# A fused attention and two-layer mixture kernel: attention beats and the low parts of q and k placed otherwise in the first token tile

**Profile.** How to read it: one execution, slowest core, us unless ns; L and a number is a source line. 1 busy time by engine, 2 the same in 40 slices (tenths; PEclk the granted TensorE clock), 3 DMA queues, 4 the chain that set the end, 5 groups by cost and what they waited for, 6 DMA issues and landing times.

```text
span 1042.4 us, 18026 instructions
## 1 busy us (share of the span) xinstructions
PE 1028.9 (99%) x5807; PEld 892.2 (86%) x5808; DVE 646.3 (62%) x1929; ACT 474.6 (46%) x980; POOL 118.2 (11%) x122
## 2 busy tenths in 40 slices
PE   9899999999999999999999999999999999999998
PEld 5698988888898898988888788988889889889896
DVE  7887777777876777755768654545535445536422
ACT  8766565565665556544454233323323223233211
POOL 0000000200200020020102011111121111211211
PEclk9999999999999999999999999999999999999999
DMA  7667545635643242133465434432524425423312
GB/s 213 190 200 237 187 131 169 233 112 171 218 131 119 91 144 81 50 114 102 135 204 188 142 104 159 150 112 89 185 78 134 153 64 191 134 69 134 115 50 102
DMA packets 77001, 145.50 MB, mean 140 GB/s; under 512 B 11901, under 2 KB 15229, under 8 KB 76801
## 3 DMA queue, kind: packets, MB, share of 16 engines
q1 hardware_dynamic: 67968, 124.38, 37.3%
q0 software_dynamic: 8960, 20.21, 5.5%
HBM read 123.56 MB, written 46.78 MB: 163 GB/s over the span
## 4 chain that ended last, share of the span: by engine, by line
PE 94%; DVE 2%; ACT 2%; issue 1%; POOL 0%; DVEq 0%; POOLq 0%; ACTq 0%
PE bank L1360 24%; PE bank L1362 24%; PE bank L1361 24%; PE bank L1529 9%; PE bank L1340 3%; PE bank L1326 3%; PE bank L1305 1%; PE bank L1537 1%; PE bank L1306 1%; PE bank L1457 1%; PE bank L1464 1%; ACT x_sc L645 1%; PE bank L1294 1%; PE bank L1379 1%; PE bank L1385 0%
## 5 line engine op out<-in xcount | busy, mean ns | idle before, releaser
L1360 PE MATMUL bank<-w_hi,g_hi 128*128 128x512 f32 x312 | 127.6, 409 | 2.8 <-DVE least L884 1.6
L1362 PE MATMUL bank<-w_hi,g_lo 128*128 128x512 f32 x312 | 122.7, 393 | 0.0
L1361 PE MATMUL bank<-w_lo,g_hi 128*128 128x512 f32 x312 | 122.0, 391 | 0.0
L703 ACT ACTIVATE relu<-bank 128x384 f32<-128x384 f32 x96 | 47.3, 492 | 150.9 <-PE bank L1362 150.9
L941 DVE SCALAR_TENSOR_TENSOR relu<-relu,sb_scale 128x384 f32<-128x384 f32 x96 | 59.3, 617 | 67.1 <-ACT relu L703 67.0
L566 POOL DMA_INDIRECT rows_scratch<-x,slot x36 | 39.2, 1090 | 501.8 <-DVE x L1022 492.7
L802 ACT ACTIVATE g_hi<-bank 128x384 fp32r<-128x384 f32 x56 | 27.5, 491 | 141.5 <-PE bank L1362 141.5
L1201 DVE SCALAR_TENSOR_TENSOR g_lo<-bank,g_hi 128x384 fp32r<-128x384 f32 x56 | 31.2, 556 | 72.2 <-ACT g_hi L802 72.0
L812 ACT ACTIVATE relu<-bank 128x512 f32<-128x512 f32 x34 | 20.4, 599 | 115.8 <-PE bank L1529 115.8
L645 ACT ACTIVATE x_sc<-x_sc,least 128x256 f32<-128x256 f32 (+1 forms) x144 | 69.8, 488 | 5.6 <-DVE least L884 4.8
L935 DVE TENSOR_TENSOR w_now_lo<-stage_a,w_now_hi 128x1024 fp32r<-128x1024 f32 x48 | 58.7, 1224 | 21.0 <-ACT w_now_hi L697 20.7
(11 more groups left out here) (218 smaller groups left out, 2726.1 us busy)
## 6 DMA issues: line engine op xcount, KB each, us to landing
stage_a<-in_w_first SPq DMA_DIRECT2D x92, 256.0 KB, 2.9
stage_a<-in_w_second SPq DMA_DIRECT2D x92, 256.0 KB, 3.1
qk_raw<-in_qk SPq DMA_DIRECT2D x112, 128.0 KB, 2.6
y_scratch<-in_blank SPq DMA_DIRECT2D x13, 768.0 KB, 6.2
stage_b<-in_w_first SPq DMA_DIRECT2D x28, 256.0 KB, 2.9
stage_b<-in_w_second SPq DMA_DIRECT2D x28, 256.0 KB, 3.7
rows_scratch<-in_blank SPq DMA_DIRECT2D x8, 774.0 KB, 6.6
rows<-rows_scratch SPq DMA_DIRECT2D x8, 774.0 KB, 6.7
```

Source lines behind the costliest of these rows:

```text
L703: act.activation(relu[:, (t * C1 + c) % GR, :], h_bank[c % 2][:, 0:TOK1], ACT.Relu).then_inc(relu_ready, 1)
L1360: pe.matmul(psum, lh, rh, start=(first and n == 0), stop=False)
L1361: pe.matmul(psum, lh, rl, start=False, stop=False)
L1362: done = pe.matmul(psum, ll, rh, start=False, stop=(last and n == len(pairs) - 1))
```

**Starting point.**

| | us |
| --- | --- |
| median of 3 runs | 1044.17 (1043.5 to 1045.13) |
| the profiled execution's own time | 1044.18 |
| its span in the profile | 1042.4 |
| TensorE matmul busy | 1028.9 (99%) |
| VectorE busy | 646.3 (62%) |
| ScalarE busy | 474.6 (46%) |
| granted TensorE clock, mean | 0.999 |
| TensorE's share of the chain that ended last | 94% |

**Task.**

```python
scores = scale * q @ k.T + slopes * -abs(rel)        # only 0 <= rel < 128 counts
x = softmax(scores) @ v                              # 2304 tokens x 512
h = np.maximum(x @ w_in, 0.0)                        # w_in 512 x 2048
x = (s * (h * h) + b) @ w_out                        # w_out 2048 x 512
noisy = x @ w_gate + log1p(exp(x @ w_noise)) * noise # 8 experts
out = sum over the top 2 experts of weight * (np.maximum(x @ w1[e], 0) @ w2[e])
```

**Change tried.** Attention beats of tile 0 stood in slots 0 to 7, 8, 9, 10, 12, 13 and 14. They now stand in slots 0, 1, 2, 4, 5, 6, 8, 9, 10, 12, 13, 14, 15 and 16: the same fourteen beats, with slots 3, 7 and 11 left free. In slots 0 to 2 ScalarE and VectorE no longer make the high and low parts of block 4 and 5 of q and k; these come in slots 2 to 7 by tables of their own (`SPLITS`, `RESTS`), with their loads (`RAWS`). In the same slots the order within ScalarE and VectorE is another, and the remainder of a weight chunk is made by VectorE one slot later, ahead of the scaling. Ahead of the tile, TensorE transposes beat 11 before it weighs the values of block 2, VectorE scales beat 11 before it forms the low part of block 1 of x, and ScalarE rounds weight chunk 1 before the last block of x. No arithmetic is added or left out.

```diff
--- before.py
+++ after.py
@@ -60,11 +60,11 @@
 
 def beat_at(t, c):
 
-    if t == 0 and c < 8:
-        return LEAD + c
+    if t == 0 and C1 - 1 <= c <= C1:
+        return LEAD + 12 + c - (C1 - 1)
     if t == T1 - 1 or c >= C1 or c % 4 == 3:
         return None
-    return LEAD + 2 + 12 * t + 3 * (c // 4) + c % 4
+    return LEAD + (2 if t else 0) + 12 * t + 3 * (c // 4) + c % 4
 
 
 def round_at(t, c):
@@ -97,6 +97,11 @@
 
 
 PLAIN, KEPT = 4, 3
+FIRST = 3
+SPLITS = {FIRST - 1: (0,), FIRST: (1, 2), FIRST + 1: (3,), FIRST + 2: (4,), FIRST + 3: (5,), FIRST + 4: (6,)}
+RESTS = {FIRST: (0, 1), FIRST + 1: (2,), FIRST + 2: (3,), FIRST + 3: (4,), FIRST + 4: (5,)}
+RAWS = {FIRST + 1: (4, 5), FIRST + 2: (6,), FIRST + 3: (7,), FIRST + 4: (8,), FIRST + 5: (9,)}
+NORMAL = LEAD + 3 * (FIRST + 5) // 4
 
 
 def keys_of(n):
@@ -428,7 +433,7 @@
                                  (row_no, "row_no"))
 
                 def beat(i):
-                    if i >= 1 and PLAIN <= (i - 1) // HP + 2 < NB:
+                    if PLAIN <= (i - 1) // HP + 2 < NB and (i < LEAD or i >= NORMAL):
                         load_raw((i - 1) // HP + 2, (i - 1) % HP)
                     n, hp = i // HP, i % HP
                     if hp == HP - 1 and VS <= n + 1 < NB:
@@ -456,6 +461,8 @@
 
                 for t in range(T1):
                     for c in range(C1 + LAG):
+                        for k in RAWS.get(c, ()) if t == 0 else ():
+                            load_raw(PLAIN + k // HP, k % HP)
                         if beat_at(t, c) is not None:
                             beat(beat_at(t, c))
                         if t == T1 - 1 and c == C1 - 3:
@@ -687,7 +694,7 @@
                         x_of_block((i - WEIGH) // HP)
                     if 0 <= i - TURN < UNITS and i > LEAD:
                         copy_t(i - TURN)
-                    if i // HP + 1 < NB:
+                    if i // HP + 1 < NB and i >= NORMAL:
                         split(i // HP + 1, i % HP)
 
                 def round_weights(r, p, use):
@@ -760,10 +767,9 @@
                 x_of_block(1)
                 for i in range(LEAD - 5, LEAD - 1):
                     copy_t(i)
+                round_weights(1, 1, None)
                 x_of_block(BLK1 - 1)
                 exps(LEAD - 1)
-                round_weights(1, 1, None)
-                split(PLAIN, 0)
                 act.wait_ge(const_in, CONSTS * 16)
                 act.wait_ge(const_done, 3)
                 for t in range(T1):
@@ -781,15 +787,32 @@
                         if t >= 1 and c != C1 and round_at(t, c) is not None:
                             r, _, p, use = round_at(t, c)
                             round_weights(r, p, use)
-                        if c < C1:
+                        if t == 0 and c < FIRST:
+                            if c >= 1:
+                                round_g(t, c - 1)
+                            if c < FIRST - 1:
+                                exps(LEAD + c)
                             relus(t, c)
-                        if 1 <= c <= C1:
-                            round_g(t, c - 1)
-                        if beat_at(t, c) is not None:
-                            beat(beat_at(t, c))
+                            if c == FIRST - 1:
+                                exps(LEAD + c)
+                            if c >= 1:
+                                copy_t(LEAD + c - TURN)
+                        else:
+                            if c < C1:
+                                relus(t, c)
+                            if 1 <= c <= C1:
+                                round_g(t, c - 1)
+                            if beat_at(t, c) is not None:
+                                beat(beat_at(t, c))
+                        if t == 0 and c >= FIRST:
+                            for k in SPLITS.get(c, ()):
+                                split(PLAIN + k // HP, k % HP)
                         if (t == 0 or c == C1) and round_at(t, c) is not None:
                             r, _, p, use = round_at(t, c)
                             round_weights(r, p, use)
+                        if t == 0 and c < FIRST:
+                            for k in SPLITS.get(c, ()):
+                                split(PLAIN + k // HP, k % HP)
                         if t >= 1 and c == 8:
                             second_weight(t - 1)
                 def tile(e, lo, more, other, later):
@@ -910,7 +933,7 @@
                 def after_scores(i):
                     if 0 <= i - 1 < UNITS:
                         normalise(i - 1)
-                    if i >= 1 and (i - 1) // HP + 1 < NB:
+                    if i >= NORMAL and (i - 1) // HP + 1 < NB:
                         rest_of_qk((i - 1) // HP + 1, (i - 1) % HP)
                     if i >= WEIGH and (i - WEIGH) % HP == 0 and i > LEAD + 1:
                         rest_of_x((i - WEIGH) // HP)
@@ -1054,12 +1077,11 @@
                 slopes_1()
                 for i in range(LEAD - 1):
                     head_beat(i)
+                normalise(LEAD - 2)
                 rest_of_x(1)
-                normalise(LEAD - 2)
                 rest_of_weights(0, 0)
                 add_bias(LEAD - 1)
                 rest_of_x(BLK1 - 1)
-                rest_of_weights(1, 1)
                 dve.wait_ge(const_in, CONSTS * 16)
                 dve.wait_ge(const_done, 3)
                 for t in range(T1):
@@ -1074,13 +1096,22 @@
                             dve.tensor_copy(w_tile[:], rows[:, :, DM]).then_inc(meta_used, 1)
                         if t >= 1 and c != C1 and round_at(t, c) is not None:
                             rest_of_weights(round_at(t, c)[0], round_at(t, c)[2])
-                        if c < C1:
+                        if t == 0 and c < FIRST:
+                            rest_of_weights(c + 1, c + 1)
+                            if c >= 1:
+                                rest_of_g(t, c - 1)
+                            normalise(i - 1)
                             square(t, c)
-                        if 1 <= c <= C1:
-                            rest_of_g(t, c - 1)
-                        if i is not None:
-                            after_scores(i)
-                        if (t == 0 or c == C1) and round_at(t, c) is not None:
+                        else:
+                            if c < C1:
+                                square(t, c)
+                            if 1 <= c <= C1:
+                                rest_of_g(t, c - 1)
+                            for k in RESTS.get(c, ()) if t == 0 else ():
+                                rest_of_qk(PLAIN + k // HP, k % HP)
+                            if i is not None:
+                                after_scores(i)
+                        if (t == 0 and c >= FIRST - 1 or c == C1) and round_at(t, c) is not None:
                             rest_of_weights(round_at(t, c)[0], round_at(t, c)[2])
                         if t >= 1 and c == 7:
                             choose(t - 1, o_bank)
@@ -1486,9 +1517,8 @@
                 transposes(LEAD - 3)
                 pe.wait_ge(biased, LEAD - 1)
                 idle_products(bank[2], 4)
-                weigh_values(BLK1 - 1, range(2))
                 transposes(LEAD - 2)
-                weigh_values(BLK1 - 1, range(2, HP))
+                weigh_values(BLK1 - 1)
                 for t in range(T1):
                     if t == 1:
                         pe.wait_ge(const_in, CONSTS * 16)
```

**Outcome.** The kernel needs nearly the same time, 0.32% less.

| | before | after |
| --- | --- | --- |
| median, us | 1043.5 (1043.19 to 1045.13, 7 runs) | 1040.53 (1040.09 to 1041.52, 7 runs) |
| profiled execution's own time, us | 1044.18 | 1041.17 |
| its span, us | 1042.4 | 1039.4 |
| ScalarE starts the high part of block 1 of x at | 25.18 | 24.35 |
| first product of tile 0 starts at | 31.03 | 29.58 |

The ratio after to before is 0.9968 (95% interval 0.9957 to 0.998): faster by 0.32%. It is the ratio of the means, which are 3.3 us apart; the medians are 3.0 us apart. TensorE's granted clock is 0.999 in both profiles. From the start of tile 1 on, the first products of the changed kernel stand 2.80 to 2.89 us ahead of the old ones as far as 283 us, so tile 1 and its followers up to there have no part in it.

A forecast was written before the change was run, and what follows sets the result against it. The prediction took TensorE to bound the first tile. Gains of 3.5 us (waits) and 0.7 us (head), less 0.6 and 0.2 us, made 3.4 us: from 1044.17 to 1040.8 us, 8 times in 10 between 1039.0 and 1042.8 us.

The forecast's parts named there:

- TensorE bounds the tile: First tile: TensorE has no idle time from 50 us on, so idling in the first slots adds to the end.
- The three waits of 0.77, 1.09 and 1.60 us: Slots 0 to 2: TensorE's three waits for the bias of the beat before all go, 3.5 us gained.
- The low parts of q and k were one of the two reasons for VectorE's lateness: First slots: low parts, two instructions of 0.42 us a slot, and a 1.23 us weight remainder stand ahead of the bias.
- What is put off comes back as a wait of 0.6 us in slot 4: Slots 3 and 4: VectorE makes the postponed low parts; block 4's scores wait some 0.6 us for the first.
- The head brings 0.7 us: Ahead of the first tile: first product starts at about 30.3 instead of 31.03 us, 0.7 us gained.
- The late beats cost 0.2 us: Near the first tile's end: two more beats and the weighing of block 5 cost 0.2 us.
- VectorE never catches up, the way to the other side: Slots 4 to 10: TensorE waits 0.7 us in seven slots, 0.5 us at tile 1: 1045.7 us; chance of slower 0.07.
- its 0.8 us given back: First tile: 0.6 us waiting for block 4's low part, and 0.2 us for late beats near the end.

**Why the prediction was right, and which of its steps were not.**

**Main cause.** The gain comes from the order of VectorE's work in the first three slots. Before, VectorE made the square, the scaling, the low parts of q and k and the remainder of the next weight chunk, and only then the bias that TensorE awaits. Now the bias stands ahead of the remainder, and remainder and scaling stand ahead of the square. With this order alone, all else as before, the kernel took 0.9978 of its time (0.9968 to 0.9987), 2.3 us less; with the old order of VectorE put back into the changed kernel it took 1.000 of it (0.9991 to 1.001), and nothing was left. The second of these runs alone would not show the size, for in it ScalarE, which makes exponentials ahead of the ReLU in the changed kernel, idled 1.68 and 1.98 us for the late bias and made VectorE wait. The runs exchanged VectorE's order as a whole; what each of its moves is worth alone was not measured. Where the time lay can be read from VectorE's rows. First those of the kernel before (bias, square, remainder, next bias), then square and next bias with the order alone:

```profile
33.35 0.42 DVE L884 CUSTOM_DVE_ANT_0 x_sc<-bank,nbias 128x256 f32<-128x256 f32 x1
...
34.05 0.62 DVE L941 SCALAR_TENSOR_TENSOR relu<-relu,sb_scale 128x384 f32<-128x384 f32 x1
...
36.76 1.23 DVE L935 TENSOR_TENSOR w_lo<-stage_a,w_hi 128x1024 fp32r<-128x1024 f32 x1 [0.27 <-ACT w_hi L697]
37.90 0.42 DVE L884 CUSTOM_DVE_ANT_0 x_sc<-bank,nbias 128x256 f32<-128x256 f32 x1
```

```profile
34.48 0.61 DVE L941 SCALAR_TENSOR_TENSOR relu<-relu,sb_scale 128x384 f32<-128x384 f32 x1
...
35.89 0.42 DVE L884 CUSTOM_DVE_ANT_0 x_sc<-bank,nbias 128x256 f32<-128x256 f32 x1
```

The square needs ScalarE's ReLU, which ended 2.99 us behind the first product in both; the square started 3.02 us behind that product before, and 3.26 us with the order alone. From the square to the next bias it was 3.85 us before, with scaling, low parts, remainder and a wait of 0.27 us in between, and 1.41 us with the order alone, where only the low parts stand in between: remainder and scaling are made for the greatest part in the time in which the square could not start. The second bias so came 4.67 instead of 6.87 us behind the first product, the third 9.49 instead of 11.90 us. From ScalarE's high part of block 1 of x, which no edit had touched, to the first product of tile 1 the kernel needed 2.44 us less. It is for the greatest part one shift of the whole chain of biases: from the second bias to the third it was 5.03 us before and 4.82 us with the order alone.

In front of the first bias, too, there were 2.37 us before, of waiting for ScalarE's half of weight chunk 1 and of its remainder (30.98 to 33.35 us), and with the order alone this bias came 2.45 us earlier against the first product. That the two numbers are alike does not make this the cause. With only the edits ahead of the tile, ScalarE rounds chunk 1 in time, and the first bias came 0.99 instead of 2.32 us behind the first product, 1.33 us earlier; but the third came at 11.61 instead of 11.90 us, for VectorE then waited ahead of the square:

```profile
32.82 0.62 DVE L941 SCALAR_TENSOR_TENSOR relu<-relu,sb_scale 128x384 f32<-128x384 f32 x1 [1.24 <-ACT relu L703]
```

**TensorE bounds the tile, so idle time of the first slots goes to the end.** Right. The row that the prediction named covers 70 to 80 us only, but matmuls were under way for 70.00 us of the 70 us from 50 to 120 us in both profiles. What was won by the start of tile 1 (2.86 us in the profiles) stood, within 0.06 us, in the first products up to 283 us, and the span fell by 3.0 us.

**The three waits of 0.77, 1.09 and 1.60 us go, 3.5 us.** The three went, but the term was too large: a wait of 1.57 us for the remainder of weight chunk 2 came in their place, so that 1.9 us of it were kept in the profile. The step that failed was to read the readiness of the weights from the two compute engines and not from the loads. Chunk 2 was issued at 29.0 and 29.5 us, behind seven issues of some 0.6 us each in one queue (six for the raw q and k of block 4, one for v), and landed 5.6 us later, where the median of such a load is about 3 us. Before, chunk 2 landed at 33.8 us and ScalarE came to it only at 35.68 us, so its load made nobody wait. With chunk 2 issued ahead of the others, the load landed 3.0 us after its issue and this wait was gone, but ScalarE then waited 2.83 us for chunk 3, since the other issues now stood ahead of that one, and the time (1041.23 us) was no better.

The Trainium skill, on the page "DMA: Bandwidth & Descriptors", section "Anatomy of one DMA — SWDGE (gpsimd) path", says that DMA engines themselves wait on no semaphore: any such wait is made by the issuing sequencer, ahead of the dispatch. That section is on loads issued by GpSimd, and these are issued by SyncE, but the traces agree: with chunk 2 put first, SyncE issued nothing from 23.6 us until 29.21 us, when the remainder of chunk 0 was done (29.18 us), and the loads of q and k behind it, which the changed kernel issues from 24.66 us on, went from 30.06 us on. In the changed kernel itself the load of chunk 2 was free to go at 27.2 us, and went at 29.0 us, when SyncE had issued what stood ahead of it.

**The low parts of q and k were one of the two reasons for VectorE's lateness.** In the new order they are hardly one. With them put back into slots 0 to 2 of the changed kernel the time stayed (0.9967 and 0.9968 of that of the kernel before); TensorE waited once for a bias, 0.71 us, and no longer the 0.62 us in slot 4. With them put off but VectorE's old order kept, beside the other edits, nothing was won: TensorE still idled 2.81 us in the first slots (3.28 us with only the edits ahead of the tile), and VectorE idled 1.62 and 1.53 us ahead of its squares instead. In that run ScalarE made its exponentials, which await the bias, ahead of the ReLU that the square awaits, and its second ReLU ended 8.25 us behind the first product, 6.69 us in the kernel before, so this can have part in the idle time. What putting off the low parts would give in the kernel before by itself, or ScalarE's order by itself, no run shows, and it stays open.

**What is put off comes back as a wait of 0.6 us in slot 4.** Right: 0.62 us, at 47.23 us, and it was not there with the low parts put back.

**The head brings 0.7 us.** Right: the first product started 5.23 us after ScalarE's high part of block 1 of x, the last instruction that no edit could have moved, instead of 5.85, 0.62 us less. By itself that gave 0.9997 of the time (0.9987 to 1.0006), less than the times resolve.

**The late beats cost 0.2 us.** They cost nothing: with the beats alone moved the way from the first product to tile 1 was 92.12 us, 92.18 before, and no wait appeared in the last slots.

**VectorE never catches up, the way to the other side.** It did not happen. VectorE was busy 8.82 of 10 us between 70 and 80 us, and yet TensorE had no idle time between the 0.62 us at 47.23 us and the first product of tile 1. The price that the prediction gave it does not come out of its own terms: without its 0.8 us given back, but with seven waits of 0.7 us and 0.5 us at tile 1, it is 1045.4 us and not 1045.7 us.

**The sum.** Predicted were 3.4 us less and 1040.8 us (1039.0 to 1042.8), measured 3.0 us less and 1040.53 us. By the terms as they came out, 0.62 for the head, 3.46 less 1.57 for the first slots and 0.62 given back, the changed kernel's profile had to win 1.9 us; it won 2.03 us from that instruction on, and 0.83 us more before any edit could act. The 3.0 us between the medians stand above the 2.03 us of this one profile. If chunk 2 usually lands sooner than the 5.6 us of this execution, as it did (3.8 to 4.8 us) in the six other kernels that issue it from this place, that would explain it, but no other execution of the changed kernel was profiled, and this stays open.

**What to carry to other kernels.**

Where one engine serves two chains, put the step that releases the bounding engine ahead of long work of the other chain, and where a step has to wait for a third engine, fill that time with work that is ready: here the new order as a whole was worth 2.3 us, once, while a first bias that came 1.33 us earlier in the old order brought less than the times resolve. Before work is moved away to relieve an engine, ask whether it is late for lack of time or for its place behind a wait; a trace shows the second as idle time ahead of the long instruction. And when a compute wait is taken out, look up when the loads behind it were issued and landed: they are the next to end a wait.

**What the runs showed of the hardware that was not expected.**

The same early products ran at very different pace from one execution to the next, though in seven of the eight profiles the granted clock reads 1.00 (2.4 GHz) in every microsecond from 1 to 13 us. Of the idle products of 128x512 in bf16, the last one that took 0.54 us or more started at 7.59 us in the profile before, at 9.29 with the low parts put back, at 9.88 with the order alone, and at 11.99 to 12.14 us in three others; with the changed kernel and with the head alone (the edits ahead of the tile), all from 5.5 us on were short (0.38 or 0.39 us). Only the profile with the low parts put back shows the clock fall: 1.00 until 7 us, 0.50 (1.2 GHz) from 8 to 10 us, 1.00 again from 11 us. Its products were short at 5.76 us (0.39 us) and long behind that; in front of the fall TensorE had been idle 0.66 and 0.16 us. A group of four of its products, and the row of a stretch in which they run (clock 0.50, the third value from the end):

```profile
7.66 1.23 PE L1328 MATMUL bank<-qk_plain 64*128 64x256 f32 x4
```

```profile
8.00:9.00 1.00, 1.00 (x5) 0.35 (x4) 0.84 (x7) 1.00 (x7) 0.00 (x0) 0.50 0.82 272
```

The idle products at 7.11 and 9.29 us took 0.62 and 0.63 us there. These are the durations of the kernel before, 0.61 to 0.63 and 1.23 us, where its clock reads 1.00. So the durations, and not the clock shown, tell the pace of these first microseconds. ScalarE's high part of block 1 of x started at 25.18, 25.20, 25.38 and 26.31 to 26.60 us, and at 24.35 us in the changed kernel and 24.59 us with the head alone. That is 2.25 us between the first and the last, not much less than the change brings, and reason enough to compare two traces from the last instruction that no edit can have moved.

The Trainium skill, on the page "TensorE: Matmul & The Clock Gate", section "What's actually happening", says that TensorE starts at 1.2 GHz and that the number of products at that rate differs from run to run of the same kernel. The spread of these rows fits that, and so do the equal durations at a clock of 0.50 in one profile; that products are long again behind short ones, as at 7.11 us there, is more than a slow start.

The landing of one load of 256 KB, issued from the same place in the same queue, took 3.8, 4.1, 4.4, 4.5, 4.5, 4.8 and 5.6 us in seven kernels; what makes the difference was not found out.
